# Expert tiles of a fused attention and two-layer MoE kernel: two tiles of every expert as one block of 256 slots, the rest in a loop

## What was changed

Each expert now has at least 2 tiles of 128 slots, which form a macro of 256 slots. Its up-projection turns the operands round: a block of 128x128 of `w_hi` or `w_lo` is stationary and the transposed tokens of all 256 slots (`xTm_hi`, `xTm_lo`) move. The result is F-major (hidden values on the partitions) and is the stationary operand of the down-projection as it stands: `hid` and its transposes are not needed for these tiles. Two groups of 128 hidden values share a bank, three banks go round (`UP_BANKS`), ACT writes `hT_hi` with Relu straight from PSUM, DVE writes `hT_lo` as max(ps, 0) - hT_hi. The down-projection of each half of the slots has a bank of its own (YM, YM + 1). Tiles beyond two are in a loop, `rest`, with the old up-projection; in layer 1 their tokens are fetched one tile ahead, once more per expert than there are tiles. The experts are written out one by one on every engine; only `rest` is a register loop. The chunks of the next expert are split two at a time between the four Relus of a macro. `sched` now holds the number of rest tiles, the most tiles an input may need are 26 and 36, and all tiles from 16 on are filled with zeros: 10 and 20 tiles of 256 KB. The buffers of the experts lie in the place of `x_sb`, outside the weights. Before the last expert of layer 1, POOL fetches the tokens of its first rest tile and then issues the 10 gathers of the final sum.

```diff
-    TMAX1 = (N + NX * (P - 1)) // P
-    TMAX2 = (2 * N + NX * (P - 1)) // P
+    MT = 2
+    TW = MT * P
+    TMAX1, TMAX2 = (MT * NX + most * (N // P - MT) for most in (1, 2))
...
-            for y_rows, least, most in ((y1_dram, NT, TMAX1), (y2_dram, 2 * NT, TMAX2)):
+            for y_rows, least, most in ((y1_dram, MT * NX, TMAX1), (y2_dram, MT * NX, TMAX2)):
                 sp.dma_start(y_rows[least * P:most * P, :].rearrange("(t p) n -> p t n", p=P),
-                             xg[:].unsqueeze(1).to_broadcast([P, most - least, DM])).then_inc(filled, 16)
+                             xr[:].unsqueeze(1).to_broadcast([P, most - least, DM])).then_inc(filled, 16)
...
+            def fetch_macro(L, e, r0, x_rows):
+                s = LS[L]
+                if e:
+                    wait(s["xm_ps"], MT * e)
+                g.tensor_copy(idx_m[:], ids[:, bass.ds(r0 + MT * e, MT)]).then_inc(s["idx_m"], 1)
+                wait(s["idx_m"], e + 1)
+                for h in range(MT):
+                    gather(xm[h][:], idx_m[:, h:h + 1], x_rows, s["xm_in"])
+
+            def fetch_rest(L, k, col, x_rows):
+                s = LS[L]
+                wait(s["xr_ps"], k + 1)
+                g.tensor_copy(idx_r[:], ids[:, bass.ds(col, 1)]).then_inc(s["idx_r"], 1)
+                wait(s["idx_r"], k + 1)
+                gather(xr[:], idx_r[:, 0:1], x_rows, s["xr_in"])
...
+                r0 = 0
+                fetch_macro(L, 0, r0, x_rows)
+                for e in range(NX):
+                    if L:
+                        fetch_rest(L, r0 + e, r0 + MT * (e + 1), x_rows)
+                    r1 = rest_before(pool, L, e + 1)
+                    if e + 1 < NX:
+                        fetch_macro(L, e + 1, r1, x_rows)
+                    elif L:
+                        first_rows(r0)
+                    if L == 0:
+                        rest_tiles(pool, r0, r1, lambda r: fetch_rest(L, r, r + MT * (e + 1), x_rows))
+                    else:
+                        rest_tiles(pool, r0, r1, lambda r: fetch_rest(L, r + e + 1, r + MT * (e + 1) + 1, x_rows))
+                    r0 = r1
+                stored(L, NX - 1, r0)
...
+                def macro(e, r0):
+                    E = e + NX * L
+                    g0 = r0 + MT * e
+                    if e:
+                        act.wait_ge(s["ym_ps"], MT * e)
+                        act.wait_ge(s["yr_ps"], r0 + 1)
+                    for i in range(KF // 2):
+                        split(E + 1, 2 * i, 2 * i + 1)
+                        n = KF // 2 * e + i
+                        act.wait_ge(s["up_ps"], n + 1)
+                        a.activation(hT_hi[:, 2 * i:2 * i + 2, :].rearrange("p k n -> p (k n)"),
+                                     ps[:, n % UP_BANKS, :], ACT.Relu).then_inc(s["up_hi"], 1)
+                    if e + 1 < NX:
+                        for h in range(MT):
+                            x_macro(e + 1, h)
+                    store(g0, MT * e + 1, ym[0][:], s["ym_out0"], s["ym_ev"])
+                    if L:
+                        x_rest(r0 + e)
+                    store(g0 + 1, MT * e + 2, ym[1][:], s["ym_out1"], s["ym_ev"])
+
+                def rest(e, r):
+                    if L == 0:
+                        x_rest(r)
+                    for hf in range(2):
+                        act.wait_ge(s["h_ps"], 2 * r + hf + 1)
+                        a.activation(hid[:, hf * FH:(hf + 1) * FH], ps[:, H0 + hf, :], ACT.Relu).then_inc(s["h_ev"], 1)
+                        if hf == 0:
+                            high(s["hT_ps"], 2 * r + 1, hT_hi[:, 0:KF // 2, 0:P], HT[0], s["hT_hi"])
+                    if L:
+                        x_rest(r + e + 1)
+                    high(s["hT_ps"], 2 * r + 2, hT_hi[:, KF // 2:KF, 0:P], HT[1], s["hT_hi"])
+                    store(r + MT * (e + 1), r + 2, yr[:], s["yr_out"], s["yr_ev"])
...
-                link(v_.tensor_tensor_scan(r_tbi[:], r_tl[:], zeros[:, 0:NX], 0.0, ALU.add, ALU.add))
-                link(v_.tensor_copy(sched[:, L, 1:NX + 1], r_tbi[:]))
-                link(v_.tensor_tensor(r_off[:], r_tbi[:], r_tl[:], ALU.subtract))
+                link(v_.tensor_tensor_scan(r_tbi[:], r_tl[:], macros[:], 0.0, ALU.add, ALU.add))
+                link(v_.tensor_tensor_scan(r_rest[:], r_tl[:], zeros[:, 0:NX], 0.0, ALU.add, ALU.add))
+                link(v_.tensor_copy(sched[:, L, 1:NX + 1], r_rest[:]))
+                link(v_.scalar_tensor_tensor(out=r_off[:], in0=r_tbi[:], scalar=float(-MT), in1=r_tl[:], op0=ALU.add,
+                                             op1=ALU.subtract))
...
+                def macro(e):
+                    E = e + NX * L
+                    for i in range(KF // 2):
+                        split(E + 1, 2 * i, 2 * i + 1)
+                        n = KF // 2 * e + i
+                        dve.wait_ge(s["up_hi"], n + 1)
+                        flat_i = lambda t: t[:, 2 * i:2 * i + 2, :].rearrange("p k n -> p (k n)")
+                        v_.scalar_tensor_tensor(out=flat_i(hT_lo), in0=ps[:, n % UP_BANKS, :], scalar=0.0,
+                                                in1=flat_i(hT_hi).bitcast(f32), op0=ALU.max,
+                                                op1=ALU.subtract).then_inc(s["up_lo"], 1)
+                    if e + 1 < NX:
+                        for h in range(MT):
+                            x_macro(e + 1, h)
+                    y_out(s["ym_ps"], MT * e + 1, s["ym_out0"], 16 * e, ym[0][:], YM, s["ym_ev"])
...
+                def macro(e, k):
+                    E, par = e + NX * L, e % 2
+                    pe.wait_ge(s["xm_hi"], MT * (e + 1))
+                    pe.wait_ge(s["xm_lo"], MT * (e + 1))
+                    weights_ready(E, NC1)
+                    for i in range(KF // 2):
+                        n = KF // 2 * e + i
+                        if n >= UP_BANKS:
+                            pe.wait_ge(s["up_lo"], n - UP_BANKS + 1)
+                        for j in range(2):
+                            fc = 2 * i + j
+                            f = slice(fc * P, (fc + 1) * P)
+                            for kk in range(KD):
+                                for m, (w_, x_) in enumerate(((w_hi, xTm_hi), (w_hi, xTm_lo), (w_lo, xTm_hi))):
+                                    last = te.matmul(ps[:, n % UP_BANKS, j * TW:(j + 1) * TW], w_[par][:, kk, f],
+                                                     x_[:, kk, :], start=(kk == 0 and m == 0), stop=(kk == KD - 1 and m == 2))
+                        last.then_inc(s["up_ps"], 1)
+                    weights_ready(E, NCH)
+                    for h in range(MT):
+                        if MT * e + h >= 2:
+                            pe.wait_ge(s["ym_ev"], MT * e + h - 1)
+                        for fc in range(KF):
+                            if h == 0 and fc % 2 == 0:
+                                pe.wait_ge(s["up_lo"], KF // 2 * e + fc // 2 + 1)
+                            last = down(par, YM + h, slice(h * P, (h + 1) * P), fc)
+                            if h == 0 and fc in (2, 6) and e + 1 < NX:
+                                x_macro(e + 1, fc // 4)
+                            if h == 1 and fc == 2 and L:
+                                x_rest(k)
+                        last.then_inc(s["ym_ps"], 1)
...
+                def rest(e, r):
...
+                    hT(r, 0)
+                    if L:
+                        x_rest(k + 1)
+                    pe.wait_ge(s["hT_lo"], 2 * r + 1)
+                    pe.wait_ge(s["yr_ev"], r + 1)
+                    for fc in range(KF):
+                        if fc == KF // 4:
+                            if e + 1 < NX:
+                                pe.wait_ge(s["xm_lo"], MT * (e + 2))
+                            hT(r, 1)
+                        if fc == KF // 2:
+                            pe.wait_ge(s["hT_lo"], 2 * r + 2)
+                        last = down(par, YR, slice(0, P), fc)
+                    last.then_inc(s["yr_ps"], 1)
```

More of the change, by code:

```diff
@@ L523, in hT @@
[L523 to L546 removed]
+                act.sem_inc(s["yr_out"], 16)
@@ L556, in _ @@
+                for e in range(NX):
+                    macro(e, r0)
+                    r1 = rest_before(act, L, e + 1)
+                    rest_tiles(act, r0, r1, lambda r: rest(e, r))
+                    r0 = r1
             experts(0, y1_dram)
```

336 lines of the change are left out of this document (153 added, 183 removed).

## What the kernel has to compute

```python
    for e in range(E):                       # layer 0; x has 1536 rows
        mask = expert_idx == e
        h = np.maximum(x[mask] @ w1[e], 0.0)
        out[mask] = gate_w[mask, None] * (h @ w2[e])
...
    for e in range(E):                       # layer 1: 3072 pairs of token and expert
        for k in range(2):
            mask = top2[:, k] == e
            h = np.maximum(x[mask] @ w1[e], 0.0)
            out[mask] += top2_w[mask, k, None] * (h @ w2[e])
```

## Baseline

| | |
|---|---|
| median of 3 runs | 1000.03 us (999.88 to 1001.29) |
| the profiled execution's own time | 1000.74 us |
| its span | 999.0 us |
| TensorE busy | 852.6 us (85%) |
| DVE, ACT, POOL busy | 538.5, 463.1, 97.9 us |
| matmuls of experts, up (L1142) and down (L1150) | 1056 and 1056, of 512 columns |
| transposes of hidden values (L1125) | 352 |
| mean granted TensorE clock | 0.94 |

### Profiler output for the unedited kernel

One profiled execution on the slowest core, in us unless ns is written; L12 is line 12 of the kernel. 1 busy time (PEld: TensorE's weight loads), 2 busy tenths in 40 slices (PEclk: granted clock), 3 DMA queues, 4 the chain that ended last, 5 costly groups with the idle time before them and its releaser, 6 DMA issues.

```text
span 999.0 us, 13571 instructions
## 1 busy us (share of the span) xinstructions
PE 852.6 (85%) x4312; PEld 628.2 (63%) x4313; DVE 538.5 (54%) x912; ACT 463.1 (46%) x756; POOL 97.9 (10%) x149
## 2 busy tenths in 40 slices
PE   5899999999926999999996349999999999999870
PEld 3566666666615777777773137777777777777650
DVE  5777777777566555555553654252534525252115
ACT  5676777777735444445552214242534424252210
POOL 1000000000001100111104001010010001010414
PEclk9999999999967999999997759999999999999895
DMA  6712220300017555666655225161624424331418
GB/s 205 270 64 81 86 84 24 131 19 23 1 68 260 194 181 186 205 209 200 209 192 171 101 64 169 42 211 41 201 75 167 157 95 136 116 116 42 137 34 270
DMA packets 51171, 130.73 MB, mean 131 GB/s; under 512 B 6904, under 2 KB 8952, under 8 KB 50880
## 3 DMA queue, kind: packets, MB, share of 16 engines
q1 hardware_dynamic: 35584, 87.73, 26.4%
q0 software_dynamic: 6560, 21.50, 7.4%
q10 hardware_dynamic: 8992, 21.04, 5.4%
HBM read 104.43 MB, written 24.64 MB: 129 GB/s over the span
## 4 chain that ended last, share of the span: by engine, by line
PE 74%; DVE 7%; issue 5%; ACT 4%; DMA 4%; ACTq 2%; POOL 2%; another core or an unknown queue 1%; POOLq 0%; SPq 0%; DVEq 0%
PE ps L1150 25%; PE ps L1142 18%; PE ps L973 7%; PE ps L996 7%; PE ps L982 6%; PE ps L1125 4%; PE ps L1118 2%; ACT w_hi L533 2%; PE ps L963 1%; PE ps L1009 1%; DVE ysb L871 1%; POOL y_high L332 1%; DMA xg<-x_tokens,idx_now 1%; DVE row_low L668 1%
## 5 line engine op out<-in xcount | busy, mean ns | idle before, releaser
L533 ACT ACTIVATE w_hi<-raw 128x1024 fp32r<-128x1024 f32 x120 | 120.8, 1052 | 126.2 <-issue 92.5
L861 DVE TENSOR_TENSOR w_lo<-raw,w_hi 128x1024 fp32r<-128x1024 f32 x120 | 141.6, 1221 | 62.9 <-ACT w_hi L533 62.9
L1150 PE MATMUL ps<-w_hi,hT_hi 128*128 128x512 f32 x352 | 149.8, 426 | 5.4 <-DVE hT_lo L852 0.5
L1142 PE MATMUL ps<-w_hi,xT_hi 128*128 128x512 f32 x352 | 143.8, 409 | 3.7 <-DVE xT_lo L846 1.9
L1142 PE MATMUL ps<-w_hi,xT_lo 128*128 128x512 f32 x352 | 139.5, 396 | 0.0
L1142 PE MATMUL ps<-w_lo,xT_hi 128*128 128x512 f32 x352 | 139.3, 396 | 0.0
L1150 PE MATMUL ps<-w_hi,hT_lo 128*128 128x512 f32 x352 | 139.1, 395 | 0.0
L1150 PE MATMUL ps<-w_lo,hT_hi 128*128 128x512 f32 x352 | 138.2, 393 | 0.0
L852 DVE TENSOR_TENSOR hT_lo<-ps,hT_hi 128x512 fp32r<-128x512 f32 x88 | 60.9, 692 | 138.2 <-ACT hT_hi L525 131.0
L668 DVE TENSOR_REDUCE row_low<-ps 128x1 f32<-128x768 f32 x96 | 91.7, 955 | 45.2 <-PE ps L973 44.6
L521 ACT ACTIVATE hid<-ps 128x512 f32<-128x512 f32 x88 | 52.4, 595 | 136.2 <-PE ps L1142 124.3
(11 more groups left out here) (196 smaller groups left out, 1030.1 us busy)
## 6 DMA issues: line engine op xcount, KB each, us to landing
raw<-in_moe_w SPq DMA_DIRECT2D x128, 512.0 KB, 3.9
y_sorted<-ysb ACTq DMA_DIRECT2D x44, 256.0 KB
rows_K<-in_k SPq DMA_DIRECT2D x8, 768.0 KB, 4.3
rows_Q<-in_q SPq DMA_DIRECT2D x8, 768.0 KB, 5.9
y_sorted<-xg SPq DMA_DIRECT2D x2, 1792.0 KB, 13.4
v<-in_v SPq DMA_DIRECT2D x8, 384.0 KB, 3.4
x_tokens<-x_sb ACTq DMA_DIRECT2D x2, 1536.0 KB, 5.1
x_tokens<-x_sb ACTq DMA_DIRECT2D x4, 768.0 KB
```

The costliest lines, as they stand in the source:

```text
L533: a.activation(w_hi[1 - par][:, c, :], raw[:, c % RING, :], ACT.Copy).then_inc(split_hi, 1)
L861: v_.tensor_tensor(w_lo[1 - par][:, c, :], raw[:, c % RING, :], w_hi[1 - par][:, c, :].bitcast(f32), ALU.subtract).then_inc(split_lo, 1)
L1142: last = te.matmul(ps[:, H0 + hf, :], x_[:, kk, :], w_[:, kk, w], start=(kk == 0 and i == 0), stop=(kk == KD - 1 and i == 2))
L1150: last = te.matmul(ps[:, YB, :], x_[:, fc, :], w_[:, c, w], start=(fc == 0 and i == 0), stop=(fc == KF - 1 and i == 2))
```

## Measured

Faster: a run takes 2.7% less time than it did.

The changed kernel takes 973.18 us (median of 4 runs, 971.67 to 975.78); the kernel before, timed beside it, 1000.66 (999.88 to 1001.87). The ratio is 0.9727, 95% interval 0.9703 to 0.9751. So it is faster, and the time lies in the range of 936 to 984 us, but the gain is 27.5 us where 40.7 were forecast.

The account below looks back on a forecast made before the run. TensorE was taken to bound both expert stages, and ACT's order once per expert. From 1000.7 us, 51.7 less for the experts, plus 1 routing, 1 straight code and 10 fills gave 961, stated as 960; range 936 to 984.

Parts of the forecast that it names:

- Tiles don't multiply: Expert stages: no expert has fewer than two tiles, so 16 + 28 tiles stay: 16 macros, 12 rest tiles in layer 1.
- Up-projection of a macro: TensorE in a macro: 96 matmuls of 256 columns at 0.12 us, 11.5 us, 0.6 more than before.
- Both slower rivals: Up-projection's weight loads: as the pace, 192 ns each, 1071 us (chance 0.05); or not hidden at all, 1098 us (0.01).
- A macro at 23.8: Expert stages: 256 slots take 23.3 us plus 0.5 added for the tie; 24.2 in layer 1 with the rest tile's transpose.
- rest tiles at 12.67: Layer 1: tiles beyond two take 12.67 us each, as before the change.
- bare macro of 23.3: TensorE's macro without the tie: 11.5 up-projection, 10.9, 0.7 for x's transposes, 0.2 of restarts.
- the tie: Macro's down-projection: the fourth Relu's low part and TensorE both reach 16.2 us, as chunks land late; 0.5 us added.
- The zero fills: Attention: 7.5 instead of 3.5 MB delay pair 1's bit rows; TensorE stops 8 us, half clock costs 2; cost 10.
- Start of an expert stage: Ahead of a layer's first matmul: two gathers and two dependent transposes, 3 us later; routing 1 more.
- Layer 1, -26.7: Layer 1's experts: 28.7 less, including the last expert's third tile (6.4 late, 1.8 usual), and 2 more for the first expert.
- the rivals: Fills hidden, 950 us (0.18); split chain bounds macros, 984 (0.15); weight loads pace, 1071 (0.05); loads in the open, 1098 (0.01).
- the straight code: Every engine: experts written out, plus a branch over an unused block once an expert; 0 to 8 us, taken as 1.

Follow-up runs that it names:

- no_pair: Changed kernel with each product's three matmuls reordered so no two in a row share a stationary block; 971.06 us, one execution.
- split_order: Changed kernel with the next expert's chunks split in the order 0,1,2, Relu 0, 3, Relu 1, 4, Relu 2, 5,6, Relu 3, 7; 966.79 us.
- two_banks: Changed kernel with the transposes of the first macro's two halves in two PSUM banks; 969.30 us, ratio 0.9699.
- gathers_end: Changed kernel with the 10 gathers of first summands behind the last expert instead of beside its macro; 979.43 us, ratio 0.9792.
- gathers_paced: Changed kernel with at most two of the 10 gathers of first summands under way at once; 966.73 us, ratio 0.9673.

## Afterwards

### Why the prediction was right, and where its sizes were off

The time lies in the range, but the range is wide (936 to 984) and the time is nearer its upper end; what bears the forecast out is its signs in the trace. Every stage that missed its forecast came out on the long side.

- **Tiles don't multiply.** Right: `ym` is written 32 times by DVE and `yr` 12 times, 16 macros and 12 rest tiles.
- **Up-projection of a macro, 0.12 us a matmul.** Right to the last digit, 11.51 us for 96. Both slower rivals fell, and no_pair takes away the doubt that two of three neighbours share a block. (The rule of the Trainium skill, TensorE: Matmul & The Clock Gate, section The mechanism, by which a load overlaps only where the row groups differ, is contradicted here too, by the 0.120 us. The same section also lets a load into a background weight buffer go ahead of matmuls in flight, and the 0.120 us would agree with that.)
- **A macro at 23.8, rest tiles at 12.67.** Right: layer 0 takes 168.0 us for the seven from 354.4 on, 24.0 each; 23.9 and 12.6 in layer 1. The bare macro of 23.3 is met by 23.4, the shortest between two macros in split_order, and the 0.5 for the tie is what split_order gave back in the mean. The seven gained 191.3 - 168.0 = 23.3 us where 24.5 were forecast, and the first expert 0.25 for 0.5; this is the 1.45 us that layer 0 lacks.
- **The zero fills, +10.** Mechanism right in each of its stated marks (wait at 47, for the bit rows, half clock behind); 12.6 measured, and as the first clock drop is the same in both kernels (0.58 and 0.59), all of it goes to the fills. The size that was off is the stop: 9.8 us for 8. The lowered clock behind it was put at 2 and is an estimated 2.4. SyncE's own stop in an issue, 13.15 us long, was not in the forecast.
- **Start of an expert stage.** The term that was mis-sized. The forecast gave routing 1 us, and two gathers and two dependent transposes 3 together, 4 in all; in layer 0 it is 6.85. The transposes cost 2.2. From the last matmuls of the slot table to the start of the gather's transfer on the chain it is 2.0 more (a copy of 1.1 us on POOL and the issue of a second gather), and the transfer is on the chain 2.2 longer. In layer 0 the stretch up to the first transposes is thus 4.65 longer, 3.65 more than the forecast had there by the table; between the layers it is 1.65, 0.65 more. These pieces are read from the traces alone: two_banks tested the transposes, but no run changed the gathers.
- **Layer 1, -26.7.** -22.95. The step that failed is the last expert: "POOL's 10 gathers stand ahead of its tokens now, and lie beside a macro after" took the 4.6 us excess of the earlier trace rows for the wait for tokens. The chain of before has no wait for tokens there, but 8.3 us in which DVE and ACT wait for "remote" (that the gathers cause it in that kernel too wasn't tested); and in the changed kernel the gathers cost macro 7 5.9 us (gathers_end, gathers_paced). The other pieces of the layer gave some 2 us back (steady macros of 23.9 for 24.2, and the first expert).
- **Sum.** 2.6 + 3.65 + 1.45 + 0.65 + 3.75 = 12.1 us, the difference of the two sums of the table. None of the rivals took place. What no run isolates is the straight code, put at 1 us.

What the engines wait for under the name "remote" was not seen as such. One packet of the instruction queue (16 KB) falls into the window 903 to 918, beside 800 packets of the gathers; with the gathers elsewhere one stands there too and nobody waits. That an engine's next code is held up behind the gathers' packets fits all four placings (beside the macro, later, at the end, paced), but no record says which packet ACT waited for.

### What to carry to other kernels

A change that makes the steady loop shorter is paid for at its borders: count what is issued once per stage (fills, first gathers, first transposes, the last expert) with the same care as the loop, since here they are over 10 of the 12.1 us that the forecast lacked. Large transfers that nobody needs soon belong behind the small ones that the next step waits for (worth 13 us in the trace here), and a burst of gathers beside working engines is worth pacing (5.9 us in the last expert here). Read single edits by their stage in the trace, not by the median alone, and hold a stage against other traces of the same code before a difference of 1 or 2 us is explained.

### What was not expected of the hardware

- A burst of 10 gathers of 256 KB stopped whichever engine came to new code for 4.7 to 6.6 us a time; with two under way at once nobody waited.
- With 7.5 MB of fills queued, one issue of a row load lasted 13.15 us on SyncE (5.36 with 3.5 MB), and the bit rows' issues took 0.7 to 1.8 us each.
- After a stop of TensorE of 2.2 to 3.0 us, at about 35 to 38 us, the granted clock of the window from 38 to 42 was 0.50 to 0.66 in twelve traces and 1.00 in one, and the drop was long (0.50, then 0.75) or short (0.58, then 0.99). Between the long drop and none the attention's end moved by 3.1 us.
- A weight load's record is 197 ns long while the matmuls with a block each are 120 ns apart.
